# Retention with two MLPs on one core: the outer product issued one tile later than the outputs

### What does this kernel compute?

```python
for t in range(S):
    state = gamma[None, :, None, None] * state + np.einsum('bhd,bhe->bhde', k[:, :, t], v[:, :, t])
    y[:, :, t] = scale * np.einsum('bhd,bhde->bhe', q[:, :, t], state)
...
h = x @ w_in
g = h * np.cos(h)
x = g @ w_out
...
h = x @ w_in
g = np.where(h >= 1, h, np.where(h <= -1, 0.0, (h + 1) ** 2 / 4))
out = g @ w_out
```

### Which lines change?

In tiles where the index is 2 modulo 3 TensorE now issues the outer product, and no longer in those where it is 1 modulo 3, and the wait for the scaled keys goes with it. Nothing changes on the other engines' streams, nor in the prologue.

```diff
--- before.py
+++ after.py
@@ -413,12 +413,13 @@
                         scores(blk + 1, j // 3, att)
                     elif j % 3 == 1:
                         outputs(blk + 1, j // 3, True, v_sb)
+                    else:
                         outer(blk + 1, j // 3, kn, v_sb)
 
             def body(blk, par, layer, place):
                 for j in range(FT):
                     opening = (layer, place, j) == (1, "first", 0)
-                    if layer == 1 and place != "last" and j < 3 * KT and j % 3 == 1:
+                    if layer == 1 and place != "last" and j < 3 * KT and j % 3 == 2:
 
                         pe.wait_ge(kn_scaled, KT * (blk + 1) + j // 3 + 1)
                     if opening:
```

### What did one profiled run look like?

How to read it: one execution, slowest core, us unless ns; L and a number is a source line. 1 busy time by engine, 2 the same in 40 slices (tenths; PEclk the granted TensorE clock), 3 DMA queues, 4 the chain that set the end, 5 groups by cost and what they waited for, 6 DMA issues and landing times.

```text
span 1154.6 us, 14922 instructions
## 1 busy us (share of the span) xinstructions
PE 1143.6 (99%) x5892; PEld 944.0 (82%) x5892; DVE 553.8 (48%) x836; ACT 380.6 (33%) x606; POOL 133.3 (12%) x113
## 2 busy tenths in 40 slices
PE   7999999999999999999999999999999999999998
PEld 5888888888888888888788888888888888888887
DVE  5655555555546555655554533433433433433433
ACT  2544333333333333333554322322322322322222
POOL 4554020010101101000453000000000000000000
PEclk9999999999999999999999999999999999999999
DMA  7433221031112103120441301001101001000101
GB/s 252 161 113 107 91 74 38 19 128 38 55 63 91 50 19 128 37 73 14 152 163 55 146 1 73 37 1 73 37 1 73 36 0 73 36 0 0 37 1 37
DMA packets 35481, 74.57 MB, mean 65 GB/s; under 512 B 3936, under 2 KB 4064, under 8 KB 33888
## 3 DMA queue, kind: packets, MB, share of 16 engines
q1 hardware_dynamic: 35424, 73.75, 18.2%
HBM read 54.86 MB, written 18.87 MB: 64 GB/s over the span
## 4 chain that ended last, share of the span: by engine, by line
PE 97%; DMA 1%; DVE 1%; SPq 0%; ACT 0%; issue 0%; DVEq 0%
PE up L378 45%; PE acc L401 23%; PE acc L403 23%; PE att L339 2%; PE att L318 2%; PE att L335 2%; PE att L359 1%; DMA q_sb<-in_q_t 0%; DMA raw<-in_w1u 0%; DVE x_lo L531 0%; PE att L354 0%; DVE am L470 0%; PE acc L318 0%; DVE x_lo L480 0%; SPq L211 0%
## 5 line engine op out<-in xcount | busy, mean ns | idle before, releaser
L378 PE MATMUL up<-x_hi,wu_hi 128*128 128x512 f32 x768 | 299.6, 390 | 1.1 <-DVE g_raw L513 1.1
L378 PE MATMUL up<-x_lo,wu_hi 128*128 128x512 f32 x768 | 298.8, 389 | 0.0
L378 PE MATMUL up<-x_hi,wu_lo 128*128 128x512 f32 x768 | 298.8, 389 | 0.0
L522 DVE SCALAR_TENSOR_TENSOR g_lo<-g_raw,g_hi 128x512 fp32r<-128x512 f32 x192 | 135.4, 705 | 181.9 <-ACT g_hi L607 181.9
L607 ACT ACTIVATE g_hi<-g_raw 128x512 fp32r<-128x512 f32 x192 | 121.3, 632 | 192.7 <-PE acc L403 108.8
L378 PEld LDWEIGHTS up<-x_hi,wu_hi 128*128 128x128 f32 x768 | 144.1, 188 | 33.0 <-DVE g_raw L513 2.3
L378 PEld LDWEIGHTS up<-x_hi,wu_lo 128*128 128x128 f32 x768 | 144.1, 188 | 30.0
L378 PEld LDWEIGHTS up<-x_lo,wu_hi 128*128 128x128 f32 x768 | 144.2, 188 | 29.7
L401 PE MATMUL acc<-g_hi,wd_hi 128*128 128x512 f32 x384 | 154.1, 401 | 0.0
L401 PE MATMUL acc<-g_hi,wd_lo 128*128 128x512 f32 x384 | 150.0, 391 | 0.0
L401 PE MATMUL acc<-g_lo,wd_hi 128*128 128x512 f32 x384 | 149.7, 390 | 0.0
(11 more groups left out here) (57 smaller groups left out, 897.8 us busy)
## 6 DMA issues: line engine op xcount, KB each, us to landing
q_sb<-in_q_t SPq DMA_DIRECT2D x24, 256.0 KB, 3.8
k_sb<-in_k_t SPq DMA_DIRECT2D x24, 256.0 KB, 3.8
x_hi_scratch<-x_hi SPq DMA_DIRECT2D x24, 256.0 KB, 3.0
x_lo_scratch<-x_lo SPq DMA_DIRECT2D x24, 256.0 KB, 3.3
x_hi<-x_hi_scratch SPq DMA_DIRECT2D x6, 1024.0 KB, 4.8
x_lo<-x_lo_scratch SPq DMA_DIRECT2D x6, 1024.0 KB, 6.9
kn<-in_k_n SPq DMA_DIRECT2D x22, 256.0 KB, 2.9
v_sb<-in_v_n SPq DMA_DIRECT2D x20, 256.0 KB, 2.6
```

Source lines behind the costliest of these rows:

```text
L378: last = nc.tensor.matmul(up[j % 2][:, :], w[:, j, k, :], x[:, par, k, :], start=(k == 0 and x is x_hi and w is wu_hi), stop=(k == KT - 1 ...
L522: nc.vector.scalar_tensor_tensor(out=g_lo[:, s, :], in0=g, scalar=2.0 if layer == 1 else 1.0, in1=g_hi[:, s, :].bitcast(F32), op0=ALU.mult ...
```

### What were the times without the change?

| what | value |
|---|---|
| time, median of 3 | 1156.66 us (1156.4 to 1158.01) |
| profiled execution, time | 1156.4 us |
| profiled execution, span | 1154.6 us |
| PE (TensorE) busy | 1143.6 us, 99% |
| DVE (VectorE) busy | 553.8 us, 48% |
| ACT (ScalarE) busy | 380.6 us, 33% |
| POOL (GpSimd) busy | 133.3 us, 12% |
| chain that ended last | PE 97%, DMA 1%, DVE 1% |
| PE waits, all entries | 1.9 + 1.5 + 1.4 + 1.1 + 1.1 + 0.7 us |
| mean granted clock | 0.999 |

### Did it help?

Run time went up by 0.69%.

| what | before | after |
|---|---|---|
| time, median | 1156.82 us (1156.4 to 1158.01) | 1165.62 us (1164.69 to 1165.99) |
| ratio | | 1.0069, 95% interval 1.0054 to 1.0084 |
| second timing of both | 1157.44 us (1156.24 to 1159.74) | 1164.86 us (1164.31 to 1165.35), ratio 1.0062 (1.0049 to 1.0076) |
| profiled execution, time / span | 1156.4 / 1154.6 us | 1165.51 / 1163.8 us |

What follows compares the result with a forecast made beforehand. TensorE, busy for 99% of the span, was taken to bound the kernel. Entry 0.08 plus exit 0.11, about 0.2 us with slow slots, times 20 gave 4 us: 1160.3 us forecast, range 1157.6 to 1162.8.

Steps and rivals of the forecast that it cites:

- The direction: Whole kernel: the change makes it slower, chance 0.73; within 0.2% 0.23, faster 0.04.
- the account of borders: TensorE's stream: separating outputs and outer product adds an entry and an exit, about 0.2 us, 20 times, 4 us.
- one entry: TensorE's step from a large matmul into a block of small ones: 0.31 us, 0.08 over the pace.
- one exit: TensorE's first large matmul after the outer product: 0.34 us, 0.11 over the pace.
- the outer product's own time: The sixteen outer-product matmuls on TensorE: their cost of 0.56 us moves with them.
- Nothing off the path bound: VectorE's state update and the next rows' loads, some 5 us later, should not bind; no cost.
- ScalarE to be held a little in the first chunk: First chunk: weight fetches queue behind the row loads, perhaps holding ScalarE a microsecond or two, unseen by TensorE.
- the prologue, which the prediction took as fixed: Start of the kernel, with most of TensorE's about 8 us of waits: the change does not touch it.

### Why the direction was right and the sum too small

**The direction and the mechanism held; the size did not.** The prediction said that nothing is lost but slots at the borders of the outer product once it stands alone, 0.2 us for each of 20, 4 us in all, and forecast 1160.3 us, with 1162.8 as the upper bound. The kernel took 1165.62 us in the first timing and 1164.86 in the second, 8.8 and 7.4 us more than the kernel before beside it. The main cause is the one named: from the first up product to the last matmul the trace is 7.0 us longer, 0.35 us for each of the 20 separate outer products.

That these borders are the cause is shown, not only argued. With TensorE's order left alone and only `outer_done`, the signal that releases the next rows' loads, raised a tile late the kernel took as long as before (ratio 1.0002), and the time from the first up product to the last matmul grew by 0.27 us. With the outer product separate but only half a tile later it grew by 7.06 us, as with the change. With half of the outer products moved it grew by 3.48 us. VectorE's state update, which reads the outer product, keeps its place in the tile in the changed kernel, so lateness there was never in play.

**The step that failed is the account of borders.** The prediction put it so: outputs and outer product share one entry and one exit, after the change each has its own, so add one entry (0.08 us over the pace of 0.227 from one large matmul's start to the next) and one exit (0.11, about 0.12 with the slow slots behind it, the somewhat longer intervals between the large matmuls that follow). Those two terms measured 0.09 and 0.13 and were nearly right, 4.4 us of the 7.0. But the exit was read only from the first large matmul on. The step into that matmul, from the last small one, had no price. Behind the outputs it takes 0.20 us into a large matmul and 0.10 into the outer product, so that their second part holds TensorE for 1.02 us where it held it for 0.92: +0.10, less 0.02 in the slots behind. And the outer product's own time was taken to move with it unchanged, at 0.56 us, while it is 0.615 us alone against 0.564 behind the outputs: +0.05. These 0.13 us, times 20, are the 2.6 us that the sum left out.

The rows of the weight loads show what a border inside the block has that the others lack. Before, the outer product's first weights go in at 248.12, 0.11 us ahead of its first matmul at 248.23:

```profile
248.12 0.60 PEld L359 LDWEIGHTS att<-v_sb,kn 128*64 128x64 f32 x16
```

After, they go in only when the matmul itself starts, 0.35 us behind the end of the load before:

```profile
258.45 0.19 PEld L378 LDWEIGHTS up<-x_hi,wu_lo 128*128 128x128 f32 x1
258.99 0.55 PEld L359 LDWEIGHTS att<-v_sb,kn 128*64 128x64 f32 x16 [0.35 <-issue]
```

The weight load after the outputs of the changed kernel, back into the full array, doesn't run ahead either; it starts with its matmul at 253.32:

```profile
253.32 0.19 PEld L401 LDWEIGHTS acc<-g_hi,wd_hi 128*128 128x128 f32 x1 [0.17 <-issue]
```

The weight loads' waits in the kernel after list both, 20 times each; before, neither is there (columns: total us, times, longest). The load behind the outer product starts with its matmul in both kernels, and its wait is too short for the list.

```profile
PEld att L359 <- issue: 7.0, 20, 0.4
...
PEld acc L401 <- issue: 3.4, 20, 0.2
```

Outputs' second part and outer product both use the array as 128*64, the large matmuls as 128*128. Before, a head pair crossed between the two shapes twice in this block, after it crosses four times. At all 20 places of both kernels the load at such a crossing started 0.002 us ahead of its matmul, where from one large matmul to the next it was 0.22 us, and from outputs to outer product 0.107. A single extra matmul on the full array, alone between large ones, had its load 0.23 us ahead and was entered at the pace (0.23 us); two on 64 columns of the same operand had it with the matmul and were entered in 0.32 us. That ties the entry to the shape by experiment. The Trainium skill has a rule for it, in "TensorEngine Tiling (Array Packing)", section Key Properties: "Changing tiling mode (not just tile) drains the TensorE". The trace agrees as far as it can be seen from starts: the entries of 0.32 us from a large matmul stand where the shape changes from full to part and not where it stays full; the drain itself has no row.

For the outputs' exit and for the outer product's extra 0.05 us only the rows of the two kernels speak. The 0.13 us of slow slots does not go by the shape, as it stood behind both of these extra blocks too. What makes the slots slow stays open.

**Nothing off the path bound, as predicted.** The state update began 1.6 us after the outer product had given way. The prediction expected ScalarE to be held a little in the first chunk by the weight fetches and TensorE not to see it; with only the signal for the loads late TensorE did see 0.3 us of it, once. In the changed kernel ScalarE stood 5.20 us for that weight and TensorE didn't wait.

**The rest is the prologue, which the prediction took as fixed.** In the first trace of the changed kernel the up products began 2.14 us later than before. ScalarE had waited 4.16 us for the first layer's weights there, against 3.31 before, and 0.42 us more for the next ones, and it makes x_hi in order behind them. So x_lo came 1.27 us late, and TensorE stood for 1.9 us. Then the clock fell, and the block behind the stand took 1.97 us instead of 1.09. That block before, and after:

```profile
21.15 1.09 PE L339 MATMUL att<-am,r_raw 128*64 128x128 f32 x16 [0.41 <-DVE x_lo L480]
```

```profile
22.42 1.97 PE L339 MATMUL att<-am,r_raw 128*64 128x128 f32 x16 [1.92 <-DVE x_lo L481]
```

The kernel after in stretches of 2 us, columns after the length PE, PEld, DVE, ACT and POOL busy, PEclk, DMA share, GB/s; the column PEclk is the granted clock:

```profile
20.00:22.00 2.00, 0.50 (x5) 0.31 (x3) 0.33 (x1) 1.62 (x3) 0.16 (x1) 1.00 0.77 288
22.00:24.00 2.00, 1.58 (x16) 1.57 (x16) 1.11 (x3) 0.00 (x0) 1.90 (x2) 0.58 0.03 11
24.00:26.00 2.00, 2.00 (x12) 1.63 (x8) 1.56 (x3) 0.60 (x1) 2.00 (x3) 0.56 0.00 0
```

TensorE was busy for 0.50 of 2 us, and in the next two stretches the granted clock had a mean of 0.58 and 0.56 of full speed, so mostly the lower of its two levels, 1.2 GHz. The kernel before had 1.00 from 20 to 26 us. But the first up product started at 25.38, 25.83, 26.18, 26.21, 26.52, 26.89, 27.52 and 28.50 us in the eight traces of this study, all with the same prologue, 26.21 and 27.52 of them in the changed kernel. This part moves from one execution and one build to the next by as much as it was blamed for. Whether the changed kernel's prologue is longer on average is not settled; the second timing, 7.4 us over, leaves 0.4 us for it, and the medians of all executions on record, 1157.3 us for 28 of the kernel before and 1164.8 for 12 of the changed one, leave 0.5 us. So the 8.8 us of the first timing hold 1.8 us that the borders do not explain, and most of that did not come back.

### What carries over to other kernels?

Where TensorE is the bound, keep small matmuls that use a part of the array together: each separate outer product cost 0.35 us here, more than half of the 0.56 us of work in it. To price a split, list the borders in the old and the new order, and take from the trace the start-to-start time at each one: into the block, out of its last small matmul, and out of the block that is left behind too. Then add the slow slots behind each block, which come whatever its shape. And compare two traces by stretches with the same streams, so that a prologue that varies by 3 us isn't booked to the change.

### What did the runs show of the hardware?

- A block on part of the array (64*128 or 128*64) was entered 0.32 us after the large matmul's start, at all 20 places; a full-array block of the same element type (the state product, or a single extra 128x128 matmul) in 0.23, the pace.
- The last small matmul's step into a large one took 0.20 us behind the outputs, against 0.10 into the next block of the same shape, and 0.15 us behind the outer product.
- A weight load ran 0.22 us ahead of its matmul between large matmuls and 0.107 us between two blocks on 128*64, and 0.002 us where the shape changed.
- Each small block seen here was followed by slow slots: twelve intervals behind it took 2.85 to 2.88 us against 2.72, also behind two passes of a full-array matmul.
- In one trace TensorE was busy for 0.50 of 2 us in the prologue, and the granted clock was 0.58 and 0.56 in the next 4 us. Weight fetches that held ScalarE's result 1.27 us late came out as 2.1 us at the first up product.
